# Filler products, earlier tables and a second engine for the coordinates in the first search of a routed expert layer

## What was changed

The tables `unit`, `below` and `ones` are made at the end of GpSimd's attention work instead of at the start of the expert layer; of `over` only the columns behind the comparisons are cleared. Products of the identity with itself, whose result is not read (`pe_warm`, 128x128 by 128x112, float32), stand between TensorE's products of the first search and before the last logits. In the first search GpSimd works out the coordinates while VectorE compares (`first_coords`, `dve_first_list`). The first rows are transposed transfer by transfer, each behind its own semaphore (`pe_first_x`). `pe_warm(pe, 0, WARM_LOGITS)` in the dense layer is the helper of L224, which is there before as well.

```diff
@@ dense_layers, GpSimd, behind the attention's loop
+                unit, below, ones = con["unit"], con["below"], con["ones"]
+                pool.memset(unit[:, :, :], 0.0).then_inc(made, 1)
+                pool.memset(ones[:, :], 1.0).then_inc(made, 1)
+                pool.wait_ge(made, 2)
+                for i in range(DIG):
+                    pool.memset(unit[0:RADIX[i], i, :], UNIT[i]).then_inc(made, 1)
+                pool.affine_select(out=below[:, :], in_=ones[:, :], compare_op=ALU.is_gt, fill=0.0, base=0,
+                                   pattern=[[1, 128]], channel_multiplier=-1).then_inc(made, 1)
@@ dense_layers, TensorE
                 pe_turn_y(pe, CHUNKS)
+                pe_warm(pe, 0, WARM_LOGITS)
                 pe_logits(pe, CHUNKS)
@@ experts, VectorE
+        def dve_first_list(dve):
+
+            dve.tensor_tensor(first_cmask[:, :, :], wide(third[:, :], GT), three_p.unsqueeze(1).to_broadcast([128, TILES, GT]),
+                              ALU.is_equal).then_inc(first_masked, 1)
+            link(dve, 0, dve.tensor_tensor(oneh_t, wide(within_p, GP), slot[:, :].unsqueeze(1).to_broadcast([128, TILES, GP]), ALU.is_equal))
+            dve.sem_inc(oneh_ready, 1)
+            dve_served(dve, 0)
@@ experts, TensorE
+        def pe_first_x(pe):
+
+            for c in range(GT):
+                pe.wait_ge(first_gathered[c], 16)
+                for kk in range(KC):
+                    x = pe.transpose(FIRST_X[kk][:, c * GP:(c + 1) * GP], xg[:, c, kk * 128:(kk + 1) * 128], ident[0:GP, 0:GP])
+                    if c == GT - 1:
+                        x.then_inc(x_turned, 1)
+
+        def pe_warm(pe, count):
+
+            for _ in range(count):
+                pe.matmul(bank[0][:, 0:112], ident[:, :], ident[:, 0:112], start=True, stop=True)
@@ experts, GpSimd
+        def first_coords(pool):
+            pool.wait_ge(first_masked, 1)
+            pool.tensor_scalar(coord[:, :, :, 0], first_cmask[:, :, :], part_no[:, 0:1], None, ALU.mult).then_inc(coords, 1)
+            pool.tensor_tensor(coord[:, :, :, 1], first_cmask[:, :, :], wide(tile_no[:, :], GT), ALU.mult).then_inc(coords, 1)
...
-                for t in (unit[:, :, :], full[:, :], rows[:, 2:3], over[:, :], oneh[:, TILES * GP:]):
+                spans = sorted(set((TILES * k, (TILES - 1) * k + 128) for k in RADIX))
+                for t in [full[:, :], rows[:, 2:3]] + [over[:, a:b] for a, b in spans] + [oneh[:, TILES * GP:]]:
                     pool.memset(t, 0.0).then_inc(init, 1)
-                pool.memset(ones[:, :], 1.0).then_inc(init, 1)
-                pool.wait_ge(init, 6)
-                for i in range(DIG):
-                    pool.memset(unit[0:RADIX[i], i, :], UNIT[i]).then_inc(init, 1)
-
-                pool.affine_select(out=below[:, :], in_=ones[:, :], compare_op=ALU.is_gt, fill=0.0, base=0,
-                                   pattern=[[1, 128]], channel_multiplier=-1).then_inc(init, 1)
...
+                first_coords(pool)
                 gather(pool, 0)
@@ experts, TensorE's block
-                pe.wait_ge(init, 7 + DIG)
+                pe.wait_ge(made, 3 + DIG)
+                pe.wait_ge(init, CLEARED)
+                pe_warm(pe, WARM_HEAD)
                 for m, digits in ((0, DIG), (1, EARLY_DIGITS)):
                     for i in range(digits):
                         pe_count(pe, m, i)
+                        pe_warm(pe, WARM_FULL)
                         pe_sum(pe, m, i)
+                        if i < digits - 1:
+                            pe_warm(pe, WARM_OVER[RADIX[i + 1]])
                     if m == 0:
+                        pe_warm(pe, WARM_RANK)
                         pe_rank(pe, m)
+                        pe_warm(pe, WARM_LIST)
                         pe_list(pe, m)
-                for kk in range(KC):
-                    pe_turn_x(pe, 0, kk, FIRST_X)
+                        pe_warm(pe, WARM_NEXT)
+                pe_first_x(pe)
                 pe_round(pe, 0, first=True)
@@ constants
+CLEARED = 3 + len(set(RADIX))
+WARM_LOGITS, WARM_HEAD, WARM_FULL, WARM_RANK, WARM_LIST, WARM_NEXT = 8, 18, 3, 14, 25, 28
+WARM_OVER = {32: 9, 64: 14}
```

More of the change, by code:

```diff
@@ L87, in network @@
                                 ("alive", [128, TILES], F32),
-                                ("zero", [128, TILES], F32)):
+                                ("zero", [128, TILES], F32),
+                                ("unit", [128, DIG, 128], BF16),
+                                ("below", [128, 128], BF16),
+                                ("ones", [128, 128], BF16)):
             con[name] = whole.enter_context(nc.sbuf_tensor(name, shape, dt))
-        dense_layers(nc, sem, PS, bank, ident, logits, con, qf, kf, vf, w_in, w_out, w_gate, xt_dram, y_dram)
-        experts(nc, sem, bank, ident, logits, con, w1, w2, y_dram, out)
+        made = sem("made")
+        dense_layers(nc, sem, PS, bank, ident, logits, con, made, qf, kf, vf, w_in, w_out, w_gate, xt_dram, y_dram)
+        experts(nc, sem, bank, ident, logits, con, made, w1, w2, y_dram, out)
 def routing_constants(b):
@@ L97, in routing_constants, with dense_layers @@
             b[:, 64:64 + DIG * TILES].rearrange("p (i t) -> p i t", i=DIG))
-def dense_layers(nc, sem, PS, bank, ident, logits, con, qf, kf, vf, w_in, w_out, w_gate, xt_dram, y_dram):
+def dense_layers(nc, sem, PS, bank, ident, logits, con, made, qf, kf, vf, w_in, w_out, w_gate, xt_dram, y_dram):
     ctx = ExitStack()
@@ L900, in _, with experts @@
                 pe_turn_y(pe, CHUNKS)
+                pe_warm(pe, 0, WARM_LOGITS)
                 pe_logits(pe, CHUNKS)
-def experts(nc, sem, bank, ident, logits, con, w1, w2, y_dram, out):
+def experts(nc, sem, bank, ident, logits, con, made, w1, w2, y_dram, out):
     ctx = ExitStack()
@@ L913, in sb @@
             return ctx.enter_context(nc.sbuf_tensor(name, shape, dt))
-        unit = sb("unit", [128, DIG, 128], BF16)
-        below = sb("below", [128, 128], BF16)
-        ones = sb("ones", [128, 128], BF16)
+        unit, below, ones = con["unit"], con["below"], con["ones"]
         thr, slot = con["thr"], con["slot"]
@@ L954, in experts @@
         coord = sb("coord", [128, TILES, GT, 2], BF16)
+        first_cmask = sb("first_cmask", [128, TILES, GT])
         idxg = sb("idxg", [GP, GT, 2])
@@ L982, in experts @@
         eh_ready, ehs_hi, ehs_lo, ey_ready = sem("eh_ready"), sem("ehs_hi"), sem("ehs_lo"), sem("ey_ready")
+        first_gathered = [sem(f"first_gathered{c}") for c in range(GT)]
+        first_masked, coords = sem("first_masked"), sem("coords")
         yt_ready, ey_turned = sem("yt_ready"), sem("ey_turned")
@@ L1088, in dve_list, with dve_served @@
             dve.tensor_tensor(coord[:, :, :, 1], cmask_p, wide(tile_no[:, :], GT), ALU.mult).then_inc(oneh_ready, 1)
+            dve_served(dve, m)
+        def dve_first_list(dve):
[4 more added lines that the diff above has]
+            dve_served(dve, 0)
+        def dve_served(dve, m):
             link(dve, m, dve.tensor_scalar(served[:, :], place_p, 0.5, None, ALU.is_gt))
@@ L1103, in dve_rows @@
             dve.wait_ge(own_rows, 2 * m + 2)
-            if not isinstance(m, int) or m > 0:
-                dve.wait_ge(gathered, 16 * GT * m)
+            if isinstance(m, int) and m == 1:
+                for c in range(GT):
+                    dve.wait_ge(first_gathered[c], 16)
+                dve.wait_ge(sidx_ready, 1)
+            elif not isinstance(m, int) or m > 1:
+                dve.wait_ge(gathered, 16 * GT * (m - 1))
                 dve.wait_ge(sidx_ready, m)
@@ L1126, in pe_list @@
             pe.wait_ge(oneh_ready, m + 1)
+            if isinstance(m, int) and m == 0:
+                pe.wait_ge(coords, 2)
             for t in range(TILES):
@@ L1157, in parts, with pe_turn_x @@
             return pe.matmul(psum, wl, xh, start=False, stop=last)
[L1159 to L1163, removed]
+        def pe_turn_x(pe, r, kk):
+            pe.wait_ge(gathered, 16 * GT * r)
+            pe.wait_ge(exs_lo, KC * r + kk + 1)
             for c in range(GT):
@@ L1307, in gather @@
                 pool.indirect_dma_start(out=xg[:, c, :], out_offset=None, in_=y_dram[:, :],
-                                        in_offset=bass.IndirectOffsetOnAxis(ap=gidx[:, c:c + 1].bitcast(U32), axis=0)).then_inc(gathered, 16)
+                                        in_offset=bass.IndirectOffsetOnAxis(ap=gidx[:, c:c + 1].bitcast(U32), axis=0)).then_inc(
+                                            first_gathered[c] if isinstance(r, int) and r == 0 else gathered, 16)
         def pool_w1(pool, r, f):
@@ L1357, in load_weights @@
                     if first:
-                        sp.wait_ge(gathered, 16 * GT)
+                        for c in range(GT):
+                            sp.wait_ge(first_gathered[c], 16)
                     for i in range(2):
@@ L1408, in _ @@
                     if m == 0:
-                        dve.wait_ge(init, 6)
```

(3 more changed lines are left out.)

## The computation

```python
N, D, E, F = (2304, 512, 8, 1024)
cap = N // E
logits = x @ w_gate
order = np.argsort(-logits.flatten())
for idx in order:
    tok, e = int(idx) // E, int(idx) % E
    if assigned[tok] >= 0 or counts[e] >= cap:
        continue
    assigned[tok] = e
    counts[e] += 1
for e in range(E):
    mask = assigned == e
    out[mask] = np.maximum(x[mask] @ w1[e], 0.0) @ w2[e]
```

## The kernel as it stood

| | us |
|---|---|
| time before, median of 3 runs | 904.91 (904.59 to 908.59) |
| the profiled execution, its own time | 908.68 |
| its span | 906.9 |
| PE busy in the span | 831.0 (92%) |
| DVE busy | 524.6 (58%) |
| ACT busy | 405.0 (45%) |
| POOL busy | 320.8 (35%) |
| mean granted TensorE clock | 0.961 of full |

### Its profile

One profiled execution on the slowest core, in us unless ns is written; L12 is line 12 of the kernel. 1 busy time (PEld: TensorE's weight loads), 2 busy tenths in 40 slices (PEclk: granted clock), 3 DMA queues, 4 the chain that ended last, 5 costly groups with the idle time before them and its releaser, 6 DMA issues. The chain is left out here.

```text
span 906.9 us, 21131 instructions
## 1 busy us (share of the span) xinstructions
PE 831.0 (92%) x7622; PEld 752.8 (83%) x7622; DVE 524.6 (58%) x1426; ACT 405.0 (45%) x999; POOL 320.8 (35%) x324
## 2 busy tenths in 40 slices
PE   4987999999999999999999999943999999999995
PEld 3876878888888888888898989833999999999995
DVE  5655885676566656755444344447767766766620
ACT  3435554454455444535444444402354454454451
POOL 5542220221122112201000000013687787787791
PEclk9976999999999999999999999965999999999998
DMA  8874532032122320311100000004536525525610
GB/s 187 185 174 121 143 99 78 24 82 79 52 63 76 84 74 23 89 51 38 47 1 25 23 0 24 1 24 146 195 111 214 175 88 211 195 68 211 211 54 27
DMA packets 100389, 85.49 MB, mean 94 GB/s; under 512 B 64752, under 2 KB 72944, under 8 KB 100336
## 3 DMA queue, kind: packets, MB, share of 16 engines
q1 hardware_dynamic: 97264, 75.34, 28.3%
q0 software_dynamic: 3072, 9.44, 3.4%
HBM read 70.60 MB, written 14.16 MB: 93 GB/s over the span
## 5 line engine op out<-in xcount | busy, mean ns | idle before, releaser
L466 PE MATMUL PS<-xs,W 128*128 128x256 f32 x1728 | 237.4, 287 | 3.1 <-DVE xs L553 3.1
L466 PEld LDWEIGHTS PS<-xs,W 128*128 128x128 f32 x1728 | 225.1, 191 | 14.8 <-issue 7.2
L466 PE MATMUL PS<-W,g 128*128 128x512 f32 x864 | 226.7, 399 | 4.8 <-DVE g L593 4.5
L466 PEld LDWEIGHTS PS<-W,g 128*128 128x128 f32 x864 | 153.7, 189 | 38.4 <-DVE g L593 9.3
L560 ACT ACTIVATE scratch<-PS,minus 128x256 f32<-128x256 f32 x144 | 68.3, 474 | 227.7 <-DVE scratch L584 227.7
L584 DVE TENSOR_SCALAR scratch<-PS 128x256 f32<-128x256 f32 x144 | 60.9, 423 | 122.8 <-PE PS L466 121.2
L387 POOL TENSOR_TENSOR P<-P,top 128x640 f32<-128x640 f32 x16 | 22.9, 1431 | 256.6 <-DVE top L345 256.6
L1313 POOL TENSOR_TENSOR w1s<-w1r,w1s 128x512 fp32r<-128x512 f32 x64 | 80.5, 1287 | 26.1 <-ACT w1s L1225 25.9
L1155 PE MATMUL PS<-exs,w1s 128*128 128x288 f32 x256 | 81.5, 318 | 2.8 <-DVE ehs L1278 2.8
L1329 POOL TENSOR_TENSOR w2s<-w2r,w2s 128x512 fp32r<-128x512 f32 x64 | 80.8, 1285 | 7.7 <-ACT w2s L1249 7.5
L1155 PE MATMUL PS<-ehs,w2s 128*128 128x288 f32 x256 | 80.4, 314 | 1.1 <-POOL w2s L1329 1.1
(11 more groups left out here) (169 smaller groups left out, 1404.9 us busy)
## 6 DMA issues: line engine op xcount, KB each, us to landing
w1r<-in_moe_w SPq DMA_DIRECT2D x16, 1024.0 KB, 6.0
w2r<-in_moe_w SPq DMA_DIRECT2D x16, 1024.0 KB, 6.9
qn<-in_q SPq DMA_DIRECT2D x32, 144.0 KB, 4.0
kn<-in_k SPq DMA_DIRECT2D x32, 144.0 KB, 4.3
vd<-in_v SPq DMA_DIRECT2D x16, 288.0 KB
xt<-xT SPq DMA_DIRECT2D x16, 288.0 KB, 2.3
y<-scratch SPq DMA_DIRECT2D x18, 256.0 KB, 2.2
vw<-in_v SPq DMA_DIRECT2D x68, 64.0 KB, 2.4
```

The source lines that it names most:

```text
L466: r = pe.matmul(psum, wsel(w[i]), xsel(x[j]), start=first and t == 0, stop=last and t == 2)
```

## On the chip

Run time went up by 1.6%.

The changed kernel takes 920.78 us (median of 10 runs) against 907.41 us for the kernel before (10 runs). The ratio is 1.0155, with a 95% interval of 1.0131 to 1.018: the change makes the kernel slower, by 14 us (12 to 16).

A forecast was written before the change was run, and what follows sets the result against it. It took an engine-to-engine chain, VectorE comparing and TensorE counting in turn, as the bound. Filler costs of 14.3 us, less 1.0 for the clock and about 2 for idle time, gave about +11 us: 916 us, range 906 to 920.

The forecast's parts named there:

- 14.3 us of cost less 3 of gain: Whole change: fillers add 14.3 us, less 1.0 for the clock and about 2 for vanishing idle time, about +11 us.
- the fillers are longer than the gaps: Between TensorE's products: most gaps are smaller than their fillers, at 0.235 us a filler; 10.6 us lost up to the list.
- logits: Before the last logits: 8 fillers take 1.9 us in a gap of 1.1, losing 0.8 us.
- head: Start of the first search: 18 fillers, 4.2 us, eat up the early tables and lose 0.5 us.
- a narrow digit: First search: 3 fillers (0.70 us) in 0.33 idle, 9 (2.1) in 1.48; 1.0 us lost each, three times.
- a wide one: First search, wide digit: 14 fillers take 3.3 us before the next count, where 2.08 is idle; 1.6 us lost each, twice.
- rank: First search, before the rank: 14 fillers lose 1.1 us.
- list: First search, before the list: 25 fillers take 5.9 us in a gap of 4.2, losing 1.6 us.
- behind the list: After the list: 28 fillers and the second search's put the turning of the first rows 3.7 us after the gather's landing.
- the last sum: Last of the six digits: 3 fillers take 0.70 us before a sum where TensorE idles 0.33; 0.4 us lost.
- less 1.0 for the clock and about 2 us for TensorE's idle time in round 0 that vanishes: First rows and products at full clock gain about 1 us; starting round 0 later removes about 2 us of idle time.
- tables and coordinates: First search: early tables start the key digits about 1.35 us sooner; coordinates leaving VectorE save about 0.3 us.

## Looking back

### Why the prediction was right in its direction and wrong in its size

The prediction was 916 us, 11 above the 904.91 us that three runs of the kernel before gave then, with a range up to 920. Measured are 920.78 us, 14 more than before by the ratio. Of the 4.8 us between the two, 2.5 are the reference itself, whose median over ten runs is 907.41. The rest is in the sizes of the terms: 14.3 us of cost less 3 of gain, where the stages of the traces show about 12 of cost, 0.3 of gain, and 1.9 us that no term had. The fillers priced too high make up in part for the gain that did not come and the cost that was missing; that the sum lies only 2 us below the stages' 13.3 is partly luck.

**The main cause was forecast: the fillers are longer than the gaps.** With the filler counts set to zero the kernel took 907.61 us, a ratio of 1.0032 to the kernel before, where the changed kernel has 1.0155. The difference, some 11 us, is the fillers. As many fillers of a fraction of the duration (bf16, 0.05 us for one at the head, 0.09 later at half clock) gave 1.0029: it is their time, not their number. In the changed kernel's trace, the group of the expert layer's fillers by weight loads (busy us, mean ns of one, idle before):

```profile
L1211 PEld LDWEIGHTS PS<-ident 128*128 128x128 f32 x346 | 40.0, 192 | 1.1 <-issue 1.1
```

346 loads for 173 fillers held the loader 40.0 us: 0.116 us a load, 0.231 a filler. (A single record lasts 192 ns, as each begins before the last one ends.) The prediction had 0.235, from five fillers in the attention. The step that carried it was to notice ten records for five products: a float32 product is loaded and run twice. Whoever takes the record for the product sees half the price, and by it nearly every count would fit its gap.

The Trainium skill, "TensorE: Matmul & The Clock Gate", section "LDWEIGHTS (loading the stationary operand)", gives a load about its columns over 1.2 in ns, by our working some 107 ns for 128 columns. The trace agrees within a tenth, with 116 ns.

**The single terms were some 2 us too large together.** Expected and measured: logits 0.8 and 0.66 us; head 0.5 and 0.1 (4.4 us to the first count before, 4.5 after); a narrow digit 1.0 and 0.82, a wide one 1.6 and 1.33 (3.08 to 4.41 us); rank 1.1 and 0.98; list 1.6 and 1.37; behind the list 3.7 and 3.4. With 0.3 us at the last sum (0.4 expected) that makes 12 instead of 14.3. The price of a filler was a little high: 0.235 us is the busy time of a group divided by its products, tail included, but what the chain loses is the time to the start of the product behind the group, 0.222 us a filler (nine between 600.87 and 602.87, 28 between 628.95 and 635.19). Over the 181 fillers of the search, the logits and the stretch behind the list that is 2.3 us, the whole of the surplus.

**The step that failed is the subtraction, "less 1.0 for the clock and about 2 us for TensorE's idle time in round 0 that vanishes".** The changed kernel's round 0 gave back 0.3 us in all (38.92 us to the first scatter, 39.26 before). There were no 2 us of idle time to gain: TensorE's products were idle 0.83 us there before and 1.03 after (window less busy time). In both, 0.7 us of it is one wait for VectorE's part of the hidden activations, which the round's own products bring about, so starting the round later does not shorten it. The clock brought little because the kernel before had nearly all of it: 0.98 of full in round 0. In the turning, the twelve transposes took 1.19 us instead of 2.18 at the full clock, and yet the first product came 2.05 us behind their start instead of 1.88, as they now go in another order (below).

**A cost that was in no term: 1.9 us in rounds that the diff does not touch.** The new table `first_cmask` takes 216 bytes per partition (224 as allocated) and moves all that is allocated behind it, the weights' landing zones, the gathered rows and the results to be scattered among them, by 224 bytes. A gather's packet of 4,096 bytes took 236 ns on average instead of 208, a scatter's 223 instead of 212, and TensorE's loads waited 2.5 us for gathers in the rounds instead of 0.8. The kernel before with an unused table of that size alone showed the same packets (235 and 223 ns), waited 2.2 us, and took 1.4 us longer from the first scatter to the last; the changed kernel without fillers, with the table padded to 256 bytes, had 211 and 212 ns and went from 1.0032 to 0.999 of the kernel before.

The Trainium skill, "DMA: Bandwidth & Descriptors", section "How a descriptor splits into AXI transactions", says that a descriptor that does not start at a multiple of 256 bytes fetches from the boundary below, and that the unused bytes cost too. The scatters, which fetch their rows from the moved table, agree in direction, with 5% more time for a packet; for a row of 2,048 bytes that had stood on such a multiple the skill's rule comes to an estimated 71 steps of 32 bytes instead of 64, 11% more. The gathers, 13% slower, write into the moved table, of which the passage says nothing, and the first gather, which has no packets of weight loads beside it, is not slower at all (228 ns in the kernel before and in the changed one). Which boundary matters no run here tells: a shift by 256 bytes keeps the place within 64, 128 and 256 bytes alike.

**The expected gains of the other parts came, and were lost behind.** Without fillers the search was 1.5 us shorter, near the 1.65 expected of tables and coordinates. Then the turning transfer by transfer delayed the first product by 0.9 us (2.77 us after the turning began, 1.88 before): all transfers had landed when TensorE came, and the new order completes the first quarter of the columns only with the ninth of twelve transposes. And round 0 ran at 0.93 of the clock for 0.98 and took 2.3 us more. That goes with the new order too: the two kernels that turn column by column had the full clock 3.8 and 3.7 us behind the start of the turning, the four that turn transfer by transfer at half clock only 8.0 to 9.5 us behind it. They pause 0.6 us between the transposes and the first product. No run changed the order alone, so whether the order or the pause behind it delays the clock is not shown.

**Fillers do buy the clock, but the kernel before hardly lacked it.** With the same filler in fitting counts, round 0 took 39.11 us instead of 41.54 without fillers, against 39.26 in the kernel before. The digits took no longer than before, and up to the first scatter the kernel was 2.1 us ahead of the one without fillers and 0.8 ahead of the kernel before. Its total, 1.0053 of before, does not show this; in its profiled execution it took 231.19 us from the first scatter to the last, 4.3 more than before, in part for late gathers. It was not run with the padded table; whether it would then beat the kernel before is open.

### What to carry to other kernels

Before putting a filler into a chain between engines, price it by how long it holds its queue in the trace, per instruction of the source and not per record, and compare that with the gap in which the queue is free; a filler that overruns delays the chain by the excess at every link, and one that fits costs nothing. Price it at half clock where the clock can be at half when it begins. When a change adds a small table, ask how far it moves what is allocated behind it, and look at packet times in rounds that the change does not touch. Before a gain is subtracted for idle time, look up how much idle time the stretch has.

### What the runs showed of the hardware that was not expected

- With the SBUF tables moved by 224 bytes, packets of 4,096 bytes are slower: scatters by 5% (212 to 223 ns), gathers by 13% (208 to 235). All six kernels with the shift had 223 ns for scatters, both without it 212. The first gather, with next to no weight loads beside it, is not slower (228 ns before, 213 to 233 with the shift); the later ones, with dozens of packets of weight loads beside each, are.
- The clock came up at different delays behind nearly the same work. In the kernel before it was full again about 3.8 us after the turning began (the window from 634 to 636 us has 0.74), in the same kernel with an unused table after 3.7; without fillers and with the transposes in the other order, which leaves a pause of 0.6 us behind them, after about 8.9 us (0.50 until 632, 0.57 from 632 to 634, then 1.00), and in the three other such kernels after 8.0 to 9.5. That is worth 2 us in round 0.
- TensorE busy for 73% of a stretch (19.27 of 26.47 us, light bf16 products in the gaps) was granted 0.54 of its clock; busy for nearly all of it with float32 identity products, it was granted 1.00.
